# Two rectified linear units on ScalarE in place of a clamp and a square in a fused attention and feed-forward kernel

## The diff under test

Before, VectorE clamped h to between -1 and 1 (from PSUM), ScalarE squared that, VectorE took the larger of h and the square into PSUM, ScalarE rounded the result to its high part, and VectorE subtracted for the low part. Now ScalarE reads h from PSUM twice, `rise` = relu(0.5 h + 0.5) and `excess` = relu(0.5 h - 0.5); VectorE makes rise times the smaller of rise and 1, adds excess, rounds the sum to the high part and subtracts for the low part, all from SBUF. The bank of h is free once `excess` is written, and no longer once the split is done. In layer 2 the last maximum goes to `rise` in SBUF, and the high part is VectorE's there too; the third gate's bank is free after that maximum. `rise` and `excess` are one buffer each in both kernels; ScalarE's first operation on a chunk now waits for the low part of the chunk before it.

```diff
--- before.py
+++ after.py
@@ -770,8 +770,6 @@
     g_hi = [k_area[:, 2 * SLOT:2 * SLOT + NT], own_g[:, 0]]
     g_lo = [own_g[:, 1], own_g[:, 2]]
     halves = shared["halves"]
-    clamped = rise
-    squares = excess
 
 
     hid = memory.enter_context(nc.psum_tensor("hid", [P, 4, 512], F32))
@@ -783,7 +781,8 @@
     halves_done = sem("halves_done")
     hid_done, hid2_done = sem("hid_done"), sem("hid2_done")
     chunk_done = sem("chunk_done")
-    clamp_done, square_done, curve_done = sem("clamp_done"), sem("square_done"), sem("curve_done")
+    rise_done, excess_done = sem("rise_done"), sem("excess_done")
+    curve_done, g_sum_done = sem("curve_done"), sem("g_sum_done")
     g_hi_done, g_ready = sem("g_hi_done"), sem("g_ready")
     y_act_done, y_dve_done = sem("y_act_done"), sem("y_dve_done")
     gate_copied, max1_done, max2_done = sem("gate_copied"), sem("max1_done"), sem("max2_done")
@@ -876,7 +875,7 @@
             pe.wait_ge(x_ready, tile + 1)
         pe.wait_ge(w_ready, f + 1)
         if not isinstance(idx, int) or idx >= 4:
-            pe.wait_ge(g_ready, idx - 3)
+            pe.wait_ge(excess_done, idx - 3)
         first_product(pe, hid[:, f % 4, 0:NT], f, 0, par, hid_done)
 
     def early_hidden(pe, f):
@@ -905,13 +904,11 @@
             idx = tile * C2 + f
             if f == 0:
                 pe.wait_ge(x_ready, tile + (TILES1 + 1))
-            for j, free in enumerate((gate_copied, max1_done, g_ready)):
+            for j, free in enumerate((gate_copied, max1_done, max2_done)):
                 pe.wait_ge(w_ready, C1 + 2 * f + j // 2 + 1)
                 if isinstance(idx, int) and idx == 0:
                     if j == 0:
-                        pe.wait_ge(g_ready, TOTAL1)
-                elif j == 2:
-                    pe.wait_ge(g_ready, idx + TOTAL1)
+                        pe.wait_ge(excess_done, TOTAL1)
                 else:
                     pe.wait_ge(free, idx * 1)
                 first_product(pe, hid[:, j, 0:NT], 2 * f + j // 2, j % 2, par, hid2_done)
@@ -974,19 +971,15 @@
         return x_tiles[:, :, bass.ds(tile * NT + sub * P, P)]
 
     def act_program(act):
-        def high_part(src, idx, par):
-            if not isinstance(idx, int) or idx >= 2:
-                act.wait_ge(chunk_done, idx - 1)
-            act.activation(g_hi[par], src, ACT.Copy).then_inc(g_hi_done, 1)
-
-        def square(tile, f):
-
+        def relus(tile, f):
             idx = tile * C1 + f
-            act.wait_ge(clamp_done, idx + 1)
-            act.activation(squares[:], clamped[:], ACT.Square, bias=halves[:, 0:1],
-                           scale=0.5).then_inc(square_done, 1)
-            act.wait_ge(curve_done, idx + 1)
-            high_part(hid[:, f % 4, 0:NT], idx, f % 2)
+            act.wait_ge(hid_done, idx + 1)
+            if not isinstance(idx, int) or idx >= 1:
+                act.wait_ge(g_ready, idx * 1)
+            act.activation(rise[:], hid[:, f % 4, 0:NT], ACT.Relu, bias=halves[:, 0:1],
+                           scale=0.5).then_inc(rise_done, 1)
+            act.activation(excess[:], hid[:, f % 4, 0:NT], ACT.Relu, bias=halves[:, 1:2],
+                           scale=0.5).then_inc(excess_done, 1)
 
         def keep_y(tile):
 
@@ -997,13 +990,8 @@
         def gate_copy(tile, f):
             idx = tile * C2 + f
             act.wait_ge(hid2_done, idx * GATES + 1)
-            if isinstance(idx, int) and idx == 0:
-                act.wait_ge(square_done, TOTAL1)
-            else:
-                act.wait_ge(max1_done, idx * 1)
+            act.wait_ge(g_ready, idx + TOTAL1)
             act.activation(rise[:], hid[:, 0, 0:NT], ACT.Copy).then_inc(gate_copied, 1)
-            act.wait_ge(max2_done, idx + 1)
-            high_part(hid[:, 2, 0:NT], idx + TOTAL1, f % 2)
 
         def keep_out(tile):
             for sub in (0, 2):
@@ -1018,7 +1006,7 @@
             for u in range(2):
                 tile = d * 2 + u
                 for f in range(C1):
-                    square(tile, f)
+                    relus(tile, f)
                     if f == LAG1 - 1 and not (first and u == 0):
                         keep_y(tile - 1)
 
@@ -1030,7 +1018,7 @@
                     if f == LAG2 - 1 and not (first and u == 0):
                         keep_out(tile - 1)
 
-        act.wait_ge(halves_done, 1)
+        act.wait_ge(halves_done, 2)
         two_tiles1(0, first=True)
         with act.Fori(1, TILES1 // 2) as d:
             two_tiles1(d)
@@ -1050,27 +1038,31 @@
     def early_input(dve):
 
         dve.memset(halves[:, 0:1], 0.5).then_inc(halves_done, 1)
+        dve.memset(halves[:, 1:2], -0.5).then_inc(halves_done, 1)
         dve.wait_ge(*ends["scores_done"])
         dve.wait_ge(*ends["scaled"]((KC - 1) * 4 + 1))
         split_x(dve, 0, 0, 0)
 
     def dve_program(dve):
-        def low_part(src, idx, par):
+        def split_g(src, idx, par):
+            if not isinstance(idx, int) or idx >= 2:
+                dve.wait_ge(chunk_done, idx - 1)
+            dve.tensor_copy(g_hi[par], src[:]).then_inc(g_hi_done, 1)
             dve.wait_ge(g_hi_done, idx + 1)
-            dve.tensor_tensor(g_lo[par], src, g_hi[par].bitcast(F32), ALU.subtract).then_inc(g_ready, 1)
+            dve.tensor_tensor(g_lo[par], src[:], g_hi[par].bitcast(F32), ALU.subtract).then_inc(g_ready, 1)
 
         def curve(tile, f):
 
 
             idx = tile * C1 + f
-            h = hid[:, f % 4, 0:NT]
-            dve.wait_ge(hid_done, idx + 1)
-            if not isinstance(idx, int) or idx >= 1:
-                dve.wait_ge(square_done, idx * 1)
-            dve.tensor_scalar(clamped[:], h, -1.0, 1.0, ALU.max, ALU.min).then_inc(clamp_done, 1)
-            dve.wait_ge(square_done, idx + 1)
-            dve.tensor_tensor(h, h, squares[:], ALU.max).then_inc(curve_done, 1)
-            low_part(h, idx, f % 2)
+            dve.wait_ge(rise_done, idx + 1)
+            dve.scalar_tensor_tensor(out=rise[:], in0=rise[:], scalar=1.0, in1=rise[:],
+                                     op0=ALU.min, op1=ALU.mult).then_inc(curve_done, 1)
+            dve.wait_ge(curve_done, idx + 1)
+            dve.wait_ge(excess_done, idx + 1)
+            dve.tensor_tensor(excess[:], excess[:], rise[:], ALU.add).then_inc(g_sum_done, 1)
+            dve.wait_ge(g_sum_done, idx + 1)
+            split_g(excess, idx, f % 2)
 
         def keep_y(tile):
             dve.wait_ge(chunk_done, tile * C1 + C1)
@@ -1084,8 +1076,9 @@
             dve.tensor_tensor(excess[:], hid[:, 1, 0:NT], rise[:], ALU.max).then_inc(max1_done, 1)
             dve.wait_ge(hid2_done, idx * GATES + 3)
             dve.wait_ge(max1_done, idx + 1)
-            dve.tensor_tensor(hid[:, 2, 0:NT], hid[:, 2, 0:NT], excess[:], ALU.max).then_inc(max2_done, 1)
-            low_part(hid[:, 2, 0:NT], idx + TOTAL1, f % 2)
+            dve.tensor_tensor(rise[:], hid[:, 2, 0:NT], excess[:], ALU.max).then_inc(max2_done, 1)
+            dve.wait_ge(max2_done, idx + 1)
+            split_g(rise, idx + TOTAL1, f % 2)
 
         def keep_out(tile):
             dve.wait_ge(out_rows_done, tile * 2 + 2)
```

## The program it belongs to

```python
def _moe_ref(x, w_in, w_out):            # x 2304x512, w_in 512x2048
    h = x @ w_in
    beta = 1.0
    neg = h <= -beta
    pos = h >= beta
    g = np.where(pos, h, np.where(neg, 0.0, (h + beta) ** 2 / (4.0 * beta)))
    return (g @ w_out).astype(np.float32)

def _moe2_ref(x, w1, w2, w3, w_out):     # w1, w2, w3 512x768
    h = np.maximum(np.maximum(x @ w1, x @ w2), x @ w3)
    return (h @ w_out).astype(np.float32)
```

## The kernel as it stood

| | before |
|---|---|
| median of 3 runs | 1312.52 us (1310.88 to 1313.43) |
| profiled execution, its time and its span | 1312.52 us, 1310.7 us |
| TensorE matmul busy | 1264.3 us, 96% |
| VectorE busy | 763.2 us, 58% |
| ScalarE busy | 659.9 us, 50% |
| GpSimd busy | 335.9 us, 26% |
| mean granted TensorE clock | 0.993 |
| chain that ended last: TensorE / ScalarE / issue / VectorE | 78% / 13% / 5% / 2% |

### Profiler output for the unedited kernel

The page is one execution under the profiler, slowest core; times in us unless marked ns, Lnnn a source line. Parts: engine busy times, 40 slices in busy tenths (PEclk is TensorE's granted clock), DMA queues, the critical chain, the costliest instruction groups (busy, mean ns, idle before and its releaser), DMA issues.

```text
span 1310.7 us, 24528 instructions
## 1 busy us (share of the span) xinstructions
PE 1264.3 (96%) x7876; PEld 1209.9 (92%) x7876; DVE 763.2 (58%) x1579; ACT 659.9 (50%) x1570; POOL 335.9 (26%) x332
## 2 busy tenths in 40 slices
PE   7999899998989999998999999999999999999998
PEld 6989898897989898988999999999999999999997
DVE  5888788787878788884544444444453223222221
ACT  5899888887979888982222222222222111111111
POOL 4244344433444443257900000000083000000000
PEclk9999999999999999999999999999999999999999
DMA  3111111111111111022400000000031000000000
GB/s 118 47 56 56 55 28 54 37 54 46 54 55 54 52 30 54 20 68 83 133 17 1 1 1 1 1 1 0 0 113 48 1 25 6 20 25 1 24 24 24
DMA packets 59119, 48.65 MB, mean 37 GB/s; under 512 B 2976, under 2 KB 48032, under 8 KB 59040
## 3 DMA queue, kind: packets, MB, share of 16 engines
q1 hardware_dynamic: 59040, 47.72, 12.2%
HBM read 42.99 MB, written 4.72 MB: 36 GB/s over the span
## 4 chain that ended last, share of the span: by engine, by line
PE 78%; ACT 13%; issue 5%; DVE 2%; POOL 1%; DMA 1%; ACTq 0%; SPq 0%; DVEq 0%; POOLq 0%
PE hid L868 32%; PE acc L900 15%; PE trans L413 8%; ACT probs L558 6%; PE acc L932 6%; PE values L475 5%; PE scores L456 5%; PE scores L458 4%; ACT pT_hi L548 3%; PE trans L424 1%; ACT value_aux L582 1%; DVE qT L662 1%; ACT qT L571 1%; ACT X L578 1%; PE trans L434 1%
## 5 line engine op out<-in xcount | busy, mean ns | idle before, releaser
L626 DVE TENSOR_REDUCE neg_max_parts<-scores 128x1 f32<-128x384 f32 x432 | 232.8, 552 | 38.5 <-PE scores L458 26.0
L640 DVE TENSOR_TENSOR pT_lo<-trans,pT_hi 128x384 fp32r<-128x384 f32 x432 | 213.3, 549 | 23.3 <-issue 16.6
L548 ACT ACTIVATE pT_hi<-trans 128x384 fp32r<-128x384 f32 x432 | 191.7, 491 | 58.7 <-PE trans L413 55.1
L558 ACT ACTIVATE probs<-scores,neg_max 128x768 f32<-128x768 f32 (+1 forms) x288 | 212.0, 753 | 4.3 <-DVE neg_max L633 4.3
L456 PE MATMUL scores<-kT,qT 128*128 128x384 f32 x480 | 201.4, 420 | 7.2 <-ACT probs L558 6.3
L413 PE MATMUL trans<-ident,probs 128*128 128x128 f32 x1296 | 192.1, 276 | 9.7 <-DVE qT L662 6.5
L413 PEld LDWEIGHTS trans<-ident,probs 128*128 128x128 f32 x1296 | 159.3, 142 | 25.9 <-issue 8.5
L868 PE MATMUL hid<-qT,w_slots 128*128 128x384 f32 x936 | 171.5, 336 | 0.0
L868 PE MATMUL hid<-x_hi,w_slots 128*128 128x384 f32 x624 | 167.6, 335 | 0.0
L868 PEld LDWEIGHTS hid<-qT,w_slots 128*128 128x128 f32 x936 | 163.7, 188 | 1.0
L458 PE MATMUL scores<-kT,qT 128*128 128x384 f32 x480 | 163.4, 340 | 0.0
(11 more groups left out here) (101 smaller groups left out, 1997.5 us busy)
## 6 DMA issues: line engine op xcount, KB each, us to landing
k_raw<-in_k SPq DMA_DIRECT2D x16, 576.0 KB, 4.7
v_raw<-in_v SPq DMA_DIRECT2D x32, 288.0 KB, 2.8
q_raw<-in_q SPq DMA_DIRECT2D x32, 256.0 KB, 2.7
out<-X SPq DMA_DIRECT2D x18, 256.0 KB, 2.6
q_raw<-in_moe_w_out SPq DMA_DIRECT2D x14, 256.0 KB, 3.0
k_raw<-in_moe_w SPq DMA_DIRECT2D x12, 256.0 KB, 3.1
k_raw<-in_moe_w_in SPq DMA_DIRECT2D x8, 256.0 KB, 2.8
k_raw<-in_moe_w_out SPq DMA_DIRECT2D x8, 256.0 KB, 2.9
```

The lines of the kernel that those rows point to most:

```text
L548: act.activation(*tile_places(pT[0], src, t, g), ACT.Copy).then_inc(p_hi_done, 1)
L558: act.activation(probs[:, par, :].rearrange("p (n k) -> p n k", n=GROUPS)[:, ns[0]:ns[-1] + 1], scores[:, bank:bank + len(ns), 0:SB], ACT. ...
L626: dve.tensor_reduce(neg_max_parts[:, par, n:n + 1], scores[:, score_banks(u9)[n], 0:SB], AX_X, ALU.max, negate=True).then_inc(parts_done, 1)
L640: dve.tensor_tensor(*tile_places(pT[1], src, t, g), hi.bitcast(F32), ALU.subtract).then_inc(p_lo_done, 1)
```

## Measured

Change in run time: +3.0%.

The changed kernel takes 1351.97 us (median of 4, 1348.19 to 1353.04) against 1312.29 us before; the ratio is 1.0303, with a 95% interval of 1.0281 to 1.0325. Forecast were 1311.5 us, and at most 1313.8 us.

What follows compares the result with a forecast made beforehand. The prediction took TensorE to set the pace, with no matmul added or removed, so only its waits could change. 1312.5 us less 1.0 us at layer 1's tile boundaries gave 1311.5 us, range 1309.5 to 1313.8 us.

Steps and rivals of the forecast that it cites:

- the price of the new chain: Layer 1, per chunk: two ScalarE PSUM reads, then VectorE's addition, rounding and subtraction, take 2.9 us, fitting TensorE's 4.20 us.
- The rival: Layer 1, first tile: VectorE's SBUF traffic delays GpSimd's weight splits, 1 us per chunk, about 1317 us; chance of slower 0.07.
- off the path: Layers 1 and 2: the moved operations and earlier freed banks add no time, fitting within TensorE's 4.20 us or longer chunks.
- the gain of 1 us: Layer 1's five tile boundaries: the split ahead of the accumulator copies finishes earlier, saving at most 1.5 us, taken as 1.

## Afterwards

### Why the prediction was wrong

**Main cause.** The change moved VectorE's operands of layer 1 out of PSUM: all four operations of a chunk now work from SBUF alone, and beside GpSimd's splits, which read SBUF too, such an operation does not end before the GpSimd instruction that is running. While GpSimd splits weights, a chunk took 7.7 us in the first tile (addition 1.28 us instead of 0.56, rounding 2.41 instead of 0.36), and two chunks took 10.6 to 10.7 us in the last, where TensorE needs 4.2 for one. The first tile grew from 71.0 to 94.1 us and the last from 60.9 to 75.2 us; everything else grew by 1.1 us in sum. With GpSimd's splits replaced by fills that read nothing, the changed kernel took 1312.44 us, 0.9993 of the time before. With GpSimd untouched and the sum kept in PSUM it took 1321.98 us. The old kernel, with the one change that its maximum goes to SBUF, took 1318.36 us, 1.0039 times its time, and its one operation with two inputs in SBUF grew from 0.56 us to between 1.5 and 1.7 us in the first tile and to 1.06 us in the last.

The Trainium skill, "SBUF — State Buffer", section "Who interferes with whom", has this rule: VectorE's instructions with two SBUF inputs contend with GpSimd's reads, its fast two-port copies contend with all of GpSimd's work, and the later one blocks for the whole instruction. The runs agree: fills, which read nothing, left the additions at 0.558 us and slowed the copy from 0.360 to 0.621 us, and with quarter-sized GpSimd instructions the rounding took 0.70 us instead of 2.41. That the rounding is such a fast copy is inferred from its time, 0.360 us from SBUF and 0.557 from PSUM. Held operations end 0.2 to 0.4 us after GpSimd's, a little less than they take alone, so the trace doesn't show that all of their work waits.

**The step that failed** was the price of the new chain: 2.9 us per chunk, taken to hold in every tile and so to fit into TensorE's 4.20 us. The prediction took it from the operations of before, and said that they would be shorter now because they read SBUF. Without GpSimd that price is right: in the middle the chain of a chunk took 3.1 us (708.76 to 711.88 us), 0.4 of it a wait for TensorE; the rounding was shorter, at 0.360 us, and the addition and the subtraction were not, at 0.558. But the rows of before are of operations with an input in PSUM, which took 0.55 to 0.57 us whether GpSimd worked or not. They were applied to a tile in which GpSimd is busy for 47.7 of 64 us (before, 601 to 665 us), and there a chunk took 7.7 us.

**The rival had the right pair of engines and the wrong victim.** The prediction's way to a slower time let VectorE hold up GpSimd, at about 1317 us, and asked whether GpSimd would fall behind TensorE. GpSimd's subtraction of 2.40 us only grew to some 2.57 us beside VectorE's short operations; VectorE's rounding of 0.36 us grew by 2 us beside GpSimd's long ones. The trace of before had the warning: VectorE's own split of X, from SBUF alone, took 1.758 us beside an idle GpSimd, 3.84 us in the first tile (at 637.46 us, beside the two long GpSimd instructions on which the prediction built this rival) and 3.83 us in the last:

```profile
974.58 3.83 DVE L1048 TENSOR_TENSOR qT<-X,qT 128x1536 fp32r<-128x1536 f32 x1
```

**What held.** In the tiles without GpSimd and in all of layer 2, TensorE set the pace: 269.2 us against 269.7 for the four tiles in the middle, 304.8 against 304.8 for layer 2. Two relus per chunk on ScalarE, single buffers and the bank that comes free earlier were off the path there, as said. In the first tile the single buffer is part of the chain: ScalarE starts a chunk only after the low part of the one before, and VectorE idles 0.71 us for it in each chunk. What a second buffer would give back there no run shows.

**Of the gain of 1 us, half came.** It was to come at the five tile boundaries of layer 1, where 0.47 us passed between two matmuls behind the copies of the accumulator. At the first boundary the gap is unchanged; at the four others it is 0.35 us. The first and the last of them in the kernel after:

```profile
699.60 0.34 PE L867 MATMUL hid<-x_hi,qT 128*128 128x384 f32 x1
700.07 0.41 PE L899 MATMUL acc<-k_split 128*128 128x384 f32 x1
...
968.96 0.34 PE L867 MATMUL hid<-x_hi,qT 128*128 128x384 f32 x1
969.31 0.41 PE L899 MATMUL acc<-k_split 128*128 128x384 f32 x1
```

Four times 0.12 us is the 0.5 us by which the four tiles in the middle are shorter. It was not more, because VectorE's rounding waits until TensorE has freed the buffer of the high part (about 697.9 us at the first boundary), and rounding, subtraction and copies, of 0.37, 0.56 and 1.03 us there, come only then, however early the sum was ready.

### What to carry to other kernels

Before moving a VectorE operand from PSUM to SBUF, look at what GpSimd does in the same stretch. Where its instructions read SBUF, price every operation with two tensors in SBUF, and every copy like this one from SBUF to SBUF, at the wait for the end of GpSimd's instruction and not at its own time. Fills held only the copy here. Compare the mean time of one line in stretches with and without GpSimd; a mean that differs on equal shapes is the sign, and the engine's busy share hides it. Keep one input in PSUM where you can (1321.98 us here against 1351.97), or keep GpSimd's instructions short (1334.55 us), and then check that GpSimd still keeps up.

### What the runs showed of the hardware

- In the first tile, four short VectorE operations and four long GpSimd instructions fall into step, one by one, so that the sum of GpSimd's instructions (1.35 + 2.57 + 1.15 + 2.58 = 7.65 us) sets the pace of VectorE's chain (7.7 us).
- An operation that reads the same SBUF tensor twice (min and multiply, both inputs rise) is held like one that reads two: 1.72 us against 0.558, and still 1.36 us when it is the only held operation of a chunk.
- Taking one held operation away can give back little, because the long instruction then meets the next one: the addition went from 1.28 to 1.95 us when the rounding moved to ScalarE, and the whole kernel gained 7 us of 40.
- Cut into quarters, a GpSimd subtraction of 1024 columns beside VectorE took 4 x 0.854 = 3.4 us instead of 2.4. In the attention (560 to 600 us) a quarter took 0.72 to 0.73 us, some 2.9 us for four, so about half of the growth comes with the cutting itself.
